# Three register reads, one transposed tile and one key load moved in a windowed-attention and mixture-of-experts kernel

## The edit

The load of the k rows of unit 2 goes from ScalarE's list to SP's, behind q of unit 2 and ahead of v of unit 0. GpSimd reads `rest_i` ahead of the wait for the last scatters, not behind it. On TensorE, the first gathered tile of group 0 is turned after chunk 4 of the first tile's second layer, and no longer after chunk 5. TensorE's first read of `third_i` stands ahead of the waits for group 0's rows and weights, and no longer behind them; the reads of the later groups stay at the start of their group.

```diff
             load_q(1)
             load_q(2)
+            load_k(2)
             load_v(0)
...
-            finish_scatter(E - 1)
             pool.wait_ge(tables_ready, 1)
             rest = pool.value_load(rest_i[0:1, 0:1], min_val=0, max_val=TABLE)
+            finish_scatter(E - 1)
...
-            for u in (1, 2):
-                own = pieces(u)[0][1]
-                act.dma_start(k_rows[:, u, :].rearrange("p (h d) -> p h d", h=H),
-                              k[0, :, own, :].rearrange("h s d -> s h d")).then_inc(k_landed[u], 16)
+            act.dma_start(k_rows[:, 1, :].rearrange("p (h d) -> p h d", h=H),
+                          k[0, :, pieces(1)[0][1], :].rearrange("h s d -> s h d")).then_inc(k_landed[1], 16)
...
-            def group(n, third):
-                after = third_of(n + 1) if n + 1 < E else None
+            def group(n, third, after=None):
+                if 0 < n < E - 1:
+                    after = third_of(n + 1)
...
-            first_second_layer(range(4, FC - 2))
+            first_second_layer(range(4, FC - 3))
             turn_rows(0, 0)
+            first_second_layer(range(FC - 3, FC - 2))
             pe.wait_ge(filled_ready, 1)
             turn_rows(0, 1)
             first_second_layer(range(FC - 2, FC)).then_inc(first_y_done, 1)
+            pe.wait_ge(sizes_ready, 1)
+            third = third_of(1)
             rows_and_weights(0)
-            pe.wait_ge(sizes_ready, 1)
-            third = group(0, None)
+            third = group(0, None, third)
```

## The computation

```python
# attention: 4 batches, 8 heads, 576 tokens, head size 64, window 128
scores = scale * np.matmul(q, k.transpose(0, 1, 3, 2))
scores = np.where((rel >= 0) & (rel < 128), scores + bias[None], -1e9)
attn = softmax(scores); x = (attn @ v) reshaped to [2304, 512]
# 8 experts, top 1, capacity 576
expert_idx = np.argmax(x @ w_gate, axis=1); gate_w = probs[np.arange(N), expert_idx]
h = relu(disp[e] @ w1[e])            # w1[e]: 512 x 1024
y = h @ w2[e]                        # w2[e]: 1024 x 512
out[i] = gate_w[i] * y[expert_idx[i], pos[i]]
```

## Where the time went without the edit

| what | value |
|---|---|
| median of three runs | 388.97 us |
| profiled execution | 388.75 us |
| its span | 387.0 us |
| TensorE busy | 370.0 us, 96% |
| VectorE / ScalarE / GpSimd busy | 252.1 / 202.2 / 145.1 us |
| chain that ended last | PE 78%, POOL 10%, DVE 5%, issue 2%, DMA 2% |
| granted TensorE clock, mean | 0.992 of full |
| scatter of a tile to `out`, issue to landing | 3.3 us |

### One profiled run, no edit

The page is one execution under the profiler, slowest core; times in us unless marked ns, Lnnn a source line. Parts: engine busy times, 40 slices in busy tenths (PEclk is TensorE's granted clock), DMA queues, the critical chain, the costliest instruction groups (busy, mean ns, idle before and its releaser), DMA issues.

```text
span 387.0 us, 8491 instructions
## 1 busy us (share of the span) xinstructions
PE 370.0 (96%) x2978; PEld 318.8 (82%) x2978; DVE 252.1 (65%) x798; ACT 202.2 (52%) x535; POOL 145.1 (37%) x192
## 2 busy tenths in 40 slices
PE   7999999998999998999999999999999999999990
PEld 6787778876877677989989989988989998989980
DVE  6788677799978763767966547556777775542120
ACT  2978878887777612664635424444637644411100
POOL 7558989945643342423042043034033240011011
PEclk9999999999999999999999999999999999999996
DMA  8999999999851111687687365664776666001001
GB/s 163 202 320 204 226 227 232 256 257 218 187 85 56 55 29 56 205 256 257 197 268 229 117 200 179 171 180 169 241 257 232 191 221 209 2 28 45 3 25 51
DMA packets 81326, 64.90 MB, mean 168 GB/s; under 512 B 63982, under 2 KB 63982, under 8 KB 81264
## 3 DMA queue, kind: packets, MB, share of 16 engines
q1 hardware_dynamic: 73600, 52.19, 51.0%
q0 software_dynamic: 3840, 11.03, 8.6%
q10 hardware_dynamic: 3824, 0.80, 1.2%
HBM read 54.56 MB, written 11.02 MB: 169 GB/s over the span
## 4 chain that ended last, share of the span: by engine, by line
PE 78%; POOL 10%; DVE 5%; issue 2%; DMA 2%; ACT 1%; SPq 1%; DVEq 0%; POOLq 0%
PE ps L1485 59%; PE ps L1343 4%; PE ps L1316 4%; POOL weights_sb L617 4%; PE ps L1354 3%; PE ps L1282 2%; PE ps L1478 2%; PE ps L1324 2%; DMA q_rows<-in_q 2%; POOL probsT L624 2%; POOL v_step L605 2%; POOL weights_sb L616 2%; DVE ps L907 1%; DVE probs L920 1%; PE ps L1400 0%
## 5 line engine op out<-in xcount | busy, mean ns | idle before, releaser
L1485 PE MATMUL ps<-weights_sb,hiddenT 128*128 128x512 f32 x480 | 118.5, 393 | 0.0
L1485 PE MATMUL ps<-rowsT_hi,weights_sb 128*128 128x256 f32 (+2 forms) x512 | 115.0, 303 | 1.0 <-DVE rowsT_lo L1163 1.0
L1485 PEld LDWEIGHTS ps<-weights_sb,hiddenT 128*128 128x128 f32 x480 | 87.6, 188 | 16.6 <-DVE hiddenT L1182 0.2
L857 ACT ACTIVATE hiddenT<-ps 128x384 fp32r<-128x384 f32 (+1 forms) x64 | 30.6, 478 | 111.8 <-PE ps L1485 111.6
L1485 PEld LDWEIGHTS ps<-rowsT_hi,weights_sb 128*128 128x128 f32 x512 | 85.8, 188 | 2.6 <-issue 1.4
L1190 DVE TENSOR_TENSOR weights_sb<-raw,weights_sb 128x1024 fp32r<-128x1024 f32 x56 | 68.4, 1222 | 17.1 <-ACT weights_sb L845 16.9
L1485 PE MATMUL ps<-rowsT_lo,weights_sb 128*128 128x256 f32 (+2 forms) x256 | 76.7, 300 | 0.0
L1182 DVE SCALAR_TENSOR_TENSOR hiddenT<-ps,hiddenT 128x384 fp32r<-128x384 f32 (+1 forms) x64 | 34.5, 539 | 56.0 <-ACT hiddenT L857 55.8
L845 ACT ACTIVATE weights_sb<-raw 128x1024 fp32r<-128x1024 f32 x56 | 58.9, 1052 | 0.0
L682 POOL DMA_INDIRECT gathered<-x_rows,src_row x21 | 23.1, 1098 | 91.9 <-DVE weight_now L1176 87.3
L743 ACT ACTIVATE probs<-probs,mins 128x128 f32<-128x128 f32 x144 | 55.6, 392 | 0.6 <-DVE mins L920 0.4
(11 more groups left out here) (175 smaller groups left out, 489.0 us busy)
## 6 DMA issues: line engine op xcount, KB each, us to landing
raw<-in_moe_w SPq DMA_DIRECT2D x64, 512.0 KB, 4.7
q_rows<-in_q SPq DMA_DIRECT2D x16, 256.0 KB, 5.9
v_rows<-in_v SPq DMA_DIRECT2D x16, 256.0 KB, 5.4
x_rows<-x_sb SPq DMA_DIRECT2D x16, 256.0 KB, 4.9
k_rows<-in_k SPq DMA_DIRECT2D x14, 256.0 KB, 6.3
k_rows<-in_k ACTq DMA_DIRECT2D x2, 256.0 KB, 7.0
v_rows<-in_v SPq DMA_DIRECT2D x4, 128.0 KB, 5.8
v_front<-in_v SPq DMA_DIRECT2D x4, 128.0 KB, 6.2
```

The lines of the kernel that those rows point to most:

```text
L857: nc.scalar.activation(hiddenT[0][c % RINGED][:, 0:P * size], hiddenT_ps(c, P * size), ACT.Relu).then_inc(hiddenT_hi, 1)
L1485: ins = te.matmul(dst, left[a], right[c], start=first and n == 0, stop=last and n == 2)
```

## A guess before measuring

TensorE was taken to bound the kernel from the seam at 152 us to its last product. 388.97 - 0.9 (seam) - 0.7 (tail) - 0.1 (start) = 387.3 us; predicted 387.4 us, range 386.6 to 388.5.

## Timing with the edit

Change in run time: -0.33%.

| | before | after |
|---|---|---|
| median | 389.02 us (8 runs, 388.32 to 389.67) | 387.62 us (8 runs, 387.37 to 388.27) |
| ratio after/before | | 0.9967, 95% interval 0.9956 to 0.9978 |
| profiled execution / its span | 388.75 / 387.0 us | 387.70 / 386.0 us |

The kernel is 1.3 us faster by the ratio. The spans of the two profiled executions differ by 1.0 us, and the traces show where.

The account below looks back on a forecast made before the run.

Parts of the forecast that it names:

- The read at the seam: TensorE, before group 0's first product: the 0.87 us of "issue" is the register read; nearly all expected back.
- The tile turned a chunk sooner: Seam into group 0: ScalarE and VectorE are freed sooner for tile 1, its parts ready about 0.1 us earlier.
- TensorE stays the bound afterwards, so the gain lasts: 0.9 us: Behind the seam: TensorE, busy 96% of the span, remains the bound, so the seam's 0.9 us reaches the end.
- The read at the tail: Behind the last scatter's landing: GpSimd's read of the rest count, moved, runs during the flight; estimated 0.7 us.
- The start: First loads: q should land sooner with the third k moved, but v's wait ends as before; 0 to 0.1 us.
- The stated way to a slower kernel: Start: third k ahead of v delays v and later loads some 2 us, eating both gains; 389.4 us, slower 0.05.

## Looking back

### Why the prediction was right in its total and wrong in what lasts

The forecast was 387.4 us from 388.97; measured are 387.62 us, ratio 0.9967 (0.9956 to 0.9978), 1.3 us less. The main cause is that two register reads no longer lie bare on the path that ends last: TensorE's read of the third tile's size ahead of group 0 (0.82 us off its idle time), and GpSimd's read of the rest count behind the last scatter's landing (0.59 us off the tail in each trace). The seam is where TensorE goes over from the first tile to group 0, the first full group. The wrong step is that the gain there was counted as lasting: half to all of it is lost again where TensorE waits for the gathered rows of group 1.

**The read at the seam: right.** The prediction took the 0.87 us of "issue" ahead of group 0's first product for the register read and expected nearly all of it back once the read stood behind two queued chunks. Moving the read alone cut the idle time from the end of the transposes to the first product from 2.40 to 1.58 us, by 0.82. The trace has the read itself: before the change it ran from 152.5 to 153.3, after it from 150.2 to 151.0, while the matmuls ahead of it lasted to 152.33. The Trainium skill, page "Advanced Engine Details and Errata", section "Sequencer and Instruction Queues", says that the sequencer pushes engine instructions into a queue and executes control instructions itself; the traces agree, for the read was over 1.3 us before the last matmul queued ahead of it ended.

**The tile turned a chunk sooner: right in kind, worth a little more.** Turning group 0's first gathered tile a chunk sooner was expected to bring 0.1 us. With read and transposes moved together the same distance is 1.41 us, 0.17 less than with the read alone: ScalarE and VectorE finish tile 0 before tile 1 arrives, and the parts are ready at 152.29 us in the changed kernel, just before the last queued matmul ends (152.33).

**"TensorE stays the bound afterwards, so the gain lasts: 0.9 us": wrong.** This is the step that failed. TensorE gained 0.99 us, and only 0.55 us were left at the last scatter in the first trace of the changed kernel; in a second trace TensorE waited 0.85 us, not 0.16, and nothing was left (from the end of group 0's transposes to the last scatter's issue 228.39 us, against 228.38 before). With the seam's changes alone 0.16 us were left of 0.99, and with the read alone 0.19 of 0.82. The same distance is 228.37 to 228.39 us in the five traces with the old seam, so what is lost is lost behind the seam and not in the spread of the early stage.

TensorE ran 1 us sooner into a gather that did not start sooner, since GpSimd issues it behind the scatter of the first tile's result (155.88 us after the change, 155.94 before). Worse, that gather also became slower. Before the change and in the four variants that left the seam alone, it took 0.98 us on GpSimd and landed 3.3 to 3.4 us after its issue. In all four traces with a faster seam and the gather in its place it took 1.59 to 1.74 us and landed after 5.3 to 5.8 us. The rows show the collision, the kernel before first, then after (timelines):

```profile
155.94 0.98 POOL L682 DMA_INDIRECT gathered<-x_rows,src_row  x1 [0.31 <-issue]
156.42 1.23 DVE L1190 TENSOR_TENSOR weights_sb<-raw,weights_sb 128x1024 fp32r<-128x1024 f32 x1 [0.52 <-ACT weights_sb L845]
...
157.84 5.98 SPq L462 DMA_DIRECT2D raw<-in_moe_w  x4
```

```profile
155.43 1.23 DVE L1189 TENSOR_TENSOR weights_sb<-raw,weights_sb 128x1024 fp32r<-128x1024 f32 x1 [0.52 <-ACT weights_sb L844]
155.88 1.64 POOL L683 DMA_INDIRECT gathered<-x_rows,src_row  x1 [0.31 <-issue]
156.85 5.97 SPq L463 DMA_DIRECT2D raw<-in_moe_w  x4
```

VectorE's split of weights follows TensorE's products and came 1 us sooner, so it was already running when GpSimd began the gather; the weight loads that it releases came 1 us sooner too. With group 1 gathered ahead of the first tile's scatter, GpSimd's part took 0.94 us, the gather landed in 3.4 us, and the loss on TensorE was gone (8.52 us from the first product to the transposes, against 8.54 before the change and 8.85 after it); 0.95 us of the seam's gain were still there at the last scatter. Of the 2.0 to 2.5 us of later landing 0.6 to 0.8 lie in the longer issue and 1.3 to 1.9 between its end and the landing. That the earlier weight loads cause the second part fits the rows but was not separated by a run.

The Trainium skill, page "SBUF — State Buffer", section "SBUF: two separate sides", says that a VectorE operation with two SBUF inputs and a GpSimd operation that reads SBUF lock each other out of a shared pair of ports for a whole instruction. Where the split began first the traces agree: GpSimd's issue ends 0.86 us behind the end of VectorE's split (157.52 and 156.66), and in a second trace 0.85 us behind it (158.23 and 157.38). Where the gather began first they do not show it: before the change the split started 0.48 us into the gather's issue and took 1.23 us, as it did after the change.

**The read at the tail: right in kind, 0.7 us expected, 0.59 us measured.** The prediction had no duration for GpSimd's read of the rest count and took the seam's 0.87 us as its bound. Such reads do have rows, in the view of their own line: 303 + 168 + 18 ns here, about 0.55 us with the gaps between. It ran from 382.04 us, behind the landing at 381.96, and GpSimd's closing DRAIN of 4.00 us followed at 382.80. With the read moved it runs beside the scatter's issue, and the distance from the landing to the DRAIN is 0.24 us in all four traces with the read moved, against 0.83 to 0.84 us in the four that left the tail alone. Two more reads behind the landing added 1.09 us there; with the read and its branch left out it was 0.06 us. The times agree as far as they can: two more reads cost 1.76 us (interval 1.1 to 2.6), leaving the read out saved 0.86 us by the ratio (0.9978, 0.9963 to 0.9994), and the move alone gave 0.9985 (0.9966 to 1.0004). The whole tail is a poor measure of the read, as the scatter's landing varies by itself from 2.64 to 3.22 us after its issue.

**The start: right in the sum, not in the course.** Moving the third k behind the third q was expected to bring 0 to 0.1 us, as v of unit 0 ends the next wait anyway. That held (13.53 and 13.48). Not foreseen was the new wait of 0.26 us for the fourth q. In the first pair of traces a stall of VectorE at 110 us, present before and absent after, hid it; such a stall came and went in traces of either load order, so the pair alone misleads. The load moved alone gave 0.9996 (0.9981 to 1.0010), not told from zero. The stated way to a slower kernel, v and all later loads 2 us late, did not come.

So the total was close in part by luck. The prediction counted 1.7 us: 0.9 at the seam, 0.7 at the tail and 0.1 at the start, which makes 387.3 us, and stated 387.4. In the two traces of the changed kernel the seam is worth 0.55 us and nothing, and the read at the tail 0.59 us, together 0.6 to 1.1 us; measured are 1.3 us, with 0.9 to 1.7 in the interval. What makes up the rest is not shown. It lies ahead of the seam or in the spread of the executions. The moved load could be part of it, as its own interval reaches from 0.7 us less to 0.4 us more.

### What to carry to other kernels

A register read that stands behind a semaphore wait costs its full length whenever that wait ends last, here 0.82 us on TensorE and 0.59 us on GpSimd; put it ahead of the wait, beside work that is still under way, and these traces show no cost. Look such a read up under its own line in the trace before you estimate it. When a distance such as the tail holds a landing, take the landing out before you compare two traces. Before counting a gain on the busiest engine as lasting, ask for each later transfer that it waits for: what starts that transfer, does it start sooner too, and by how much does it land ahead. Then ask which other engines now run sooner and what they will run into: here the same gather went from 3.3 us to over 5 us because its neighbours had moved.

### What the runs showed of the hardware

- A register read costs 0.82 us bare on TensorE (0.48 us of it the load of the value, 0.30 to 0.33 in its later reads of the same table) and 0.55 to 0.59 us on GpSimd; TensorE's read leaves no gap with two chunks of matmuls (six of 512 columns) queued ahead of it.
- GpSimd's issue of one gather of 128 rows takes 0.94 to 0.98 us undisturbed and 1.59 to 1.74 us when a VectorE operation on two SBUF inputs (1.23 us) is under way at its start, and then ends 0.85 to 0.86 us behind that operation; its landing went from 3.3 to 5.3 us and more with weight loads starting 1 us sooner as well.
- The program ends with a DRAIN of 4.00 us on GpSimd in all ten traces, whatever the tail before it.
- Executions of nearly the same early code reach the same instruction up to 1.9 us apart (150.9 to 152.8 us). Part of that is there behind the first loads, by 15 us, and part comes between 85 and 125 us. What sets it is open.
